# Gate logits of the last three chunks by three-operand instructions with a sum on VectorE

## The chip, the cores and the metric

The kernel runs on one core of a Trainium2 chip. Its time is the device time of one execution in microseconds (us), the median of several runs. TensorE multiplies matrices and transposes, VectorE and ScalarE work element by element on 128 partitions, GpSimd (POOL) does the same more slowly, and the sync engine (SP) only issues transfers. The engines run side by side and meet at semaphores; each works off its own list in order. SBUF is the memory on the core, PSUM the banks that TensorE writes into, DRAM lies outside.

## The reference, cut to what matters

An attention block gives x (2304 tokens of 512 numbers). A dense layer with a clipped quadratic follows, and then a routed layer: the tokens are given to 8 experts by their logits, each expert multiplies its 288 tokens by its own two matrices.

```python
h = x @ w_in                                   # 2304 x 512 @ 512 x 2048
g = np.where(h >= 1, h, np.where(h <= -1, 0.0, (h + 1) ** 2 / 4))
y = g @ w_out                                  # 2304 x 2048 @ 2048 x 512
logits = y @ w_gate                            # 2304 x 512 @ 512 x 8
order = np.argsort(-logits.flatten())          # tokens go to experts, best logit first, 288 each
out[mask] = np.maximum(y[mask] @ w1[e], 0.0) @ w2[e]
```

## The kernel before

The dense layer works in 9 chunks of 256 tokens (`CT`, `CHUNKS`), numbered 0 to 8. Chunks 0 to 5 (`MIXED` is 5) are mixed with attention units, chunks 6, 7 and 8 hold the dense layer alone. On VectorE, TensorE, ScalarE and SP chunks 6 and 7 are one hardware loop, chunk 8 stands by itself.

A chunk is written out by hand as steps s = 0 to 18 (`STEPS` is 19), the same on each engine (`pe_chunk`, `act_chunk`, `dve_chunk`):

- TensorE: in steps 0 to 15 h(s), 12 matmuls of 256 columns into one of two PSUM banks `H` (L570); from step 3 on Y(s-3), 6 matmuls of 512 columns that add to y (L581). So steps 0, 1 and 2 hold an h alone, and steps 16, 17 and 18 hold Y(13), Y(14), Y(15) alone. All these matmuls carry the line of their helper, L520. h(s) waits until ScalarE has emptied the bank of h(s-2) (`r_ready`), Y(f) waits for `glo_ready`, the last piece of g(f).
- VectorE, in step s: clip h(s) (L654), add up g(s-1) (L659), take the rest of g(s-2) after rounding (L663), which is what Y(s-2) waits for. In step 16 it also takes the rest of the next chunk's x in four instructions (L609), and after the last step it copies the second half of y out of PSUM (L677).
- ScalarE: from h(s) the part above 1 (L627) and the square (L628), the rounding of g(s-1) (L634), in step 16 the rounding of the next x (L604), and the copy of the first half of y (L645).

The logits of chunk c-1 are made in chunk c. In step 0 TensorE transposes y in 8 pieces (L528), ScalarE and VectorE copy the transposed halves to SBUF (L540, L544), in step 1 TensorE makes 8 matmuls of 8 columns with the gate's weights (L535, recorded as 16), and VectorE copies 128 x 16 logits out (L548). The logits of chunk 8 are made after the last step in the same way.

SP issues in chunk 5: the store of the last attention unit's x, `load_x(5)` with the x of chunk 6 (L788), then the stores of y, which wait for `y0_out` and `y1_out` at the end of the chunk (L793). After chunk 8 the experts begin with a chain on VectorE that sorts the logits.

Of the kernel before, what the change touches and what calls it, by code (L numbers as in the profile page):

```python
# [9 lines left out]
ALU = mybir.AluOpType  # L10
# [19 lines left out]
N, DM = B * S, HEADS * D  # L30
# [76 lines left out]
def dense_layers(nc, sem, PS, bank, ident, logits, con, made, qf, kf, vf, w_in, w_out, w_gate, xt_dram, y_dram):  # L107

    ctx = ExitStack()
    with ctx:  # L110
        def sb(name, shape, dt=F32):
            return ctx.enter_context(nc.sbuf_tensor(name, shape, dt))
# [16 lines left out]
        kn_odd = scratch[0:TP, 3, 0:2 * TJ * D].rearrange("p (j h d) -> p j h d", h=2, j=TJ)  # L129
        vw = [sb(f"vw{b}", [128, NB, D]) for b in range(2)]  # L130
# [4 lines left out]
        qT = sb("qT", [128, QP])  # L135
        kT = sb("kT", [128, S])
        qdT = sb("qdT", [128, SD])
        kdT = sb("kdT", [128, SD])
        mask = sb("mask", [128, G, KB])
        P = sb("P", [128, G, 2, KB])  # L140
        Pd = sb("Pd", [DP, 2, 2, SD])
        pT = sb("pT", [128, G, 128])
        pdT = sb("pdT", [DP, 2, 2, SD])
# [4 lines left out]
        rdend = sb("rdend", [DP, 2, 2])  # L148
        od = sb("od", [128, SD])
        xT = sb("xT", [128, S])  # L150

# [35 lines left out]
        y_turned, yT0_ready, yT1_ready = sem("y_turned"), sem("yT0_ready"), sem("yT1_ready")  # L187
        lg_ready, lg_out = sem("lg_ready"), sem("lg_out")

        def rows(h):  # L190
# [339 lines left out]

        def pe_logits(pe, c):
            for t in range(YT):
                pe.wait_ge((yT0_ready, yT1_ready)[t], c + 1)
# [4 lines left out]
        def act_yT(act, c):  # L538
            act.wait_ge(y_turned, YT * c + 1)
            act.activation(yT[:, 0, :, :].rearrange("p k m -> p (k m)"), A[0][:, :], ACT.Copy).then_inc(yT0_ready, 1)  # L540

        def dve_yT(dve, c):
            dve.wait_ge(y_turned, YT * c + 2)
            dve.tensor_copy(yT[:, 1, :, :].rearrange("p k m -> p (k m)"), A[1][:, :]).then_inc(yT1_ready, 1)  # L544

        def dve_logits(dve, c):
            dve.wait_ge(lg_ready, c + 1)
            dve.tensor_copy(logits[:, ds(YT * c, YT), :].rearrange("p a e -> p (a e)"), A[2][:, 0:YT * E]).then_inc(lg_out, 1)  # L548
# [10 lines left out]

        def pe_chunk(pe, c, units, first=False, last=False):  # L560
            n = 2 * c + EARLY + 1
            for s in range(FC if last else STEPS):
# [11 lines left out]
                if f >= 0:  # L574
# [10 lines left out]
                    if f < FC - 1:  # L585
                        r.then_inc(g_used, 1)
                if s == 0 and not first:
                    if units:
                        pe.wait_ge(xT_ready, n + 1)
                    pe_turn_y(pe, c)  # L590
                if s == 1 and not first:
                    if units:
                        pe.wait_ge(od_ready, n + 1)
                    pe_logits(pe, c)
                    if units:
                        pe.wait_ge(lg_out, c + 1)
# [22 lines left out]

        def act_chunk(act, c, units, first=False, more=True):  # L620
            for s in range(STEPS):
                if first and s == FIRST_PLAN[0]["turn_p"]:
                    act_units(act, c, units, s)
                if s < FC:
                    act.wait_ge(c_ready, FC * c + s + 1)
                    act.wait_ge(g_ready, FC * c + s + 1)
                    act.activation(r_sb[:, s % 2, :], H[s % 2][:, 0:CT], ACT.Relu, bias=minus[:, :]).then_inc(r_ready, 1)  # L627
                    act.activation(c_sb[:, s % 2, :], c_sb[:, s % 2, :], ACT.Square, bias=half[:, :], scale=0.5).then_inc(q_ready, 1)  # L628
                f = s - 1
                if 0 <= f < FC:  # L630
                    act.wait_ge(g_ready, FC * c + f + 3)
                    if f >= RING:
                        act.wait_ge(g_used, (FC - 1) * c + f - RING + 1)
                    act.activation(g[0][:, f % RING, :], g_sb[:, f % 2, :], ACT.Copy).then_inc(ghi_ready, 1)  # L634
                if s == 0 and not first:
# [11 lines left out]
        def dve_chunk(dve, c, units, first=False, more=True):  # L647
            for s in range(STEPS):
# [16 lines left out]
                if s == 0 and not first:  # L665
                    dve_yT(dve, c)
                if s == 1 and not first:
# [35 lines left out]
        with nc.Block() as block:  # L703
            @block.sync
            def _(sp):
# [189 lines left out]
            def _(act):  # L895
# [34 lines left out]
                with act.Fori(MIXED + 1, CHUNKS - 1) as c:  # L930
                    act_chunk(act, c, [])
                act_chunk(act, CHUNKS - 1, [], more=False)
                act_yT(act, CHUNKS)

            @block.vector
            def _(dve):
# [42 lines left out]
                dve_yT(dve, CHUNKS)  # L979
                dve_logits(dve, CHUNKS)  # L980

            @block.tensor
            def _(pe):
# [31 lines left out]
                with pe.Fori(MIXED + 1, CHUNKS - 1) as c:  # L1015
                    pe_chunk(pe, c, [])
                pe_chunk(pe, CHUNKS - 1, [], last=True)
                pe_turn_y(pe, CHUNKS)
                pe_logits(pe, CHUNKS)


# [711 lines left out]
```

## Time and profile before

| | us |
|---|---|
| median of 3 runs | 884.99 |
| lowest and highest | 881.09, 885.32 |
| the profiled execution | 886.55 |
| its span, first to last instruction | 884.8 |
| TensorE busy | 833.3 (94%) |
| VectorE busy | 520.7 (59%) |
| ScalarE busy | 407.8 (46%) |

The span is what the engines' instructions cover, the execution's own time is 1.75 us more. TensorE is busy in nearly all of the span, but a share of busy time doesn't tell what an edit is worth: that is read from the stretches in which the edited instructions lie. Times of single instructions below are their starts, in us from the span's start.

### The profile page before, as it was taken

How to read it: one execution, taken by the hardware profiler on the slowest of the kernel's cores; microseconds unless marked ns; L12 is line 12 of the kernel's file. 1: busy time of each engine (PE TensorE's matmuls, PEld its weight loads, DVE VectorE, ACT ScalarE, POOL GpSimd, SP SyncE). 2: the span in 40 equal slices, each digit the busy share in tenths (PEclk: the TensorE clock that was granted, in tenths of full speed). 3: DMA queues.
4: the chain of work that ended last, by engine and by line, in shares of the span. 5: the costliest groups of instructions: out<-in, count | busy, mean ns of one | idle time of the engine just before them, and what ended most of it. 6: DMA issues, size and time to landing. Idle time of an engine off the chain costs nothing. (4 is left out here: it accounts for less than half of the span.)

```text
span 884.8 us, 21102 instructions
## 1 busy us (share of the span) xinstructions
PE 833.3 (94%) x7658; PEld 755.2 (85%) x7658; DVE 520.7 (59%) x1424; ACT 407.8 (46%) x1006; POOL 320.5 (36%) x331
## 2 busy tenths in 40 slices
PE   7879999999999999999999999939999999999995
PEld 5667879888888898898898989839999999999995
DVE  4768856656756656664534444367766766766620
ACT  4656554445535534444444444403454454454461
POOL 5651122202202211220000000007676786787782
PEclk9979999999999989999999999967999999999998
DMA  9965521320321222201101000006625615616511
GB/s 208 256 165 149 140 67 41 94 72 20 92 79 41 65 77 73 51 35 38 49 1 49 0 24 1 8 17 218 217 63 185 226 53 206 222 48 216 201 54 44
DMA packets 99302, 85.49 MB, mean 97 GB/s; under 512 B 63665, under 2 KB 71857, under 8 KB 99249
## 3 DMA queue, kind: packets, MB, share of 16 engines
q1 hardware_dynamic: 93808, 74.74, 29.0%
q0 software_dynamic: 3072, 9.44, 3.6%
q10 hardware_dynamic: 2368, 0.59, 0.4%
q8 instruction: 34, 0.56, 0.3%
q14 instruction: 20, 0.16, 0.1%
HBM read 70.60 MB, written 14.16 MB: 96 GB/s over the span
## 5 line engine op out<-in xcount | busy, mean ns | idle before, releaser
L520 PE MATMUL PS<-xs,W 128*128 128x256 f32 x1728 | 239.7, 290 | 1.3 <-DVE xT L430 1.3
L520 PEld LDWEIGHTS PS<-xs,W 128*128 128x128 f32 x1728 | 228.3, 194 | 12.6 <-issue 3.5
L520 PE MATMUL PS<-W,g 128*128 128x512 f32 x864 | 223.6, 396 | 5.1 <-DVE g L663 4.3
L520 PEld LDWEIGHTS PS<-W,g 128*128 128x128 f32 x864 | 152.5, 188 | 36.5 <-DVE g L663 8.2
L627 ACT ACTIVATE scratch<-PS,minus 128x256 f32<-128x256 f32 x144 | 68.2, 474 | 221.7 <-DVE scratch L654 221.7
L654 DVE TENSOR_SCALAR scratch<-PS 128x256 f32<-128x256 f32 x144 | 61.0, 424 | 119.8 <-PE PS L520 119.3
L439 POOL TENSOR_TENSOR P<-P,top 128x640 f32<-128x640 f32 x11 | 13.9, 1260 | 243.6 <-DVE top L389 243.6
L1533 POOL TENSOR_TENSOR w1s<-w1r,w1s 128x512 fp32r<-128x512 f32 x64 | 80.8, 1286 | 28.5 <-ACT w1s L1421 28.2
L1328 PE MATMUL PS<-ehs,w2s 128*128 128x288 f32 x256 | 80.8, 316 | 0.0
L1328 PE MATMUL PS<-exs,w1s 128*128 128x288 f32 x256 | 80.4, 314 | 0.3 <-DVE exs L1479 0.3
L663 DVE TENSOR_TENSOR g<-g_sb,g 128x256 fp32r<-128x256 f32 x144 | 77.8, 540 | 0.1
L1329 PE MATMUL PS<-ehs,w2s 128*128 128x288 f32 x256 | 75.5, 295 | 0.0
L1329 PE MATMUL PS<-exs,w1s 128*128 128x288 f32 x256 | 75.5, 295 | 0.0
L1330 PE MATMUL PS<-ehs,w2s 128*128 128x288 f32 x256 | 75.3, 294 | 0.0
L1330 PE MATMUL PS<-exs,w1s 128*128 128x288 f32 x256 | 75.2, 294 | 0.0
L1565 POOL TENSOR_TENSOR w2s<-w2r,w2s 128x512 fp32r<-128x512 f32 x56 | 71.7, 1293 | 7.8 <-ACT w2s L1459 7.3
L628 ACT ACTIVATE scratch<-scratch,half 128x256 f32<-128x256 f32 x144 | 72.0, 500 | 0.0
L659 DVE TENSOR_TENSOR g_sb<-scratch 128x256 f32<-128x256 f32 x144 | 65.3, 454 | 1.2 <-ACT scratch L628 1.1
L1610 POOL MEMSET full<- 128x8 bf16 x1 | 0.1, 109 | 178.9 <-POOLq L703 178.9
L634 ACT ACTIVATE g<-g_sb 128x256 fp32r<-128x256 f32 x144 | 58.6, 407 | 2.3 <-DVE g_sb L659 2.2
L1455 ACT ACTIVATE ehs<-PS 128x288 fp32r<-128x288 f32 x64 | 26.3, 411 | 55.8 <-PE PS L1330 55.6
L1328 PEld LDWEIGHTS PS<-exs,w1s 128*128 128x128 f32 x256 | 48.3, 189 | 0.9 <-POOL w1s L1533 0.4
(198 smaller groups left out, 1425.9 us busy)
## 6 DMA issues: line engine op xcount, KB each, us to landing
w1r<-in_moe_w SPq DMA_DIRECT2D x16, 1024.0 KB, 5.0
w2r<-in_moe_w SPq DMA_DIRECT2D x16, 1024.0 KB
vd<-in_v SPq DMA_DIRECT2D x16, 288.0 KB
xt<-xT SPq DMA_DIRECT2D x16, 288.0 KB, 2.2
y<-scratch SPq DMA_DIRECT2D x18, 256.0 KB, 2.1
vw<-in_v SPq DMA_DIRECT2D x34, 128.0 KB, 2.7
scratch<-in_moe_w_in SPq DMA_DIRECT2D x8, 512.0 KB, 5.9
scratch<-in_moe_w_out SPq DMA_DIRECT2D x8, 512.0 KB, 5.2
```

Source lines behind the costliest of these rows:

```text
L520: r = pe.matmul(psum, wsel(w[i]), xsel(x[j]), start=first and t == 0, stop=last and t == 2)
L627: act.activation(r_sb[:, s % 2, :], H[s % 2][:, 0:CT], ACT.Relu, bias=minus[:, :]).then_inc(r_ready, 1)
L628: act.activation(c_sb[:, s % 2, :], c_sb[:, s % 2, :], ACT.Square, bias=half[:, :], scale=0.5).then_inc(q_ready, 1)
L634: act.activation(g[0][:, f % RING, :], g_sb[:, f % 2, :], ACT.Copy).then_inc(ghi_ready, 1)
L654: dve.tensor_scalar(c_sb[:, s % 2, :], H[s % 2][:, 0:CT], -1.0, 1.0, ALU.max, ALU.min).then_inc(c_ready, 1)
L659: dve.tensor_tensor(g_sb[:, f % 2, :], c_sb[:, f % 2, :], r_sb[:, f % 2, :], ALU.add).then_inc(g_ready, 1)
L663: dve.tensor_tensor(g[1][:, f % RING, :], g_sb[:, f % 2, :], g[0][:, f % RING, :].bitcast(F32), ALU.subtract).then_inc(glo_ready, 1)
L1328: pe.matmul(psum, wh, xh, start=first, stop=False)
L1329: pe.matmul(psum, wh, xl, start=False, stop=False)
L1330: return pe.matmul(psum, wl, xh, start=False, stop=last)
L1533: pool.tensor_tensor(w1s[1][:, :, c], w1r[:, :, c], w1s[0][:, :, c].bitcast(F32), ALU.subtract).then_inc(w1_lo, 1)
L1565: pool.tensor_tensor(w2s[1][:, f, :], w2r[:, f, :], w2s[0][:, f, :].bitcast(F32), ALU.subtract).then_inc(w2_lo, 1)
```

## The change

For the logits of chunks 5, 6 and 7, which are made in chunks 6, 7 and 8, TensorE's transposes and products fall away, with the copies of ScalarE and VectorE that belong to them. In their place VectorE runs 16 three-operand instructions per chunk, one for each half of the tokens and each expert: a 128 x 512 piece of y (tokens on partitions) times that expert's weights, which stand on all 128 partitions, with the sum over the 512 written to one column of `logits`. The products themselves go to `unread`. Each waits for the one before it (`unread_free`). In chunks 6 and 7 there is one at the end of each of steps 1 to 16. In chunk 8 they stand in steps 1 to 12, two of them in steps 1, 4, 7 and 10. The last is followed on VectorE by a wait for its end and a signal to ScalarE, which now waits for `lg_out` before it overwrites the first half of y.

The weights get there in two transfers that SP issues behind `load_x(5)`: one turns `w_gate` (512 x 8 in DRAM) to 8 x 512, element by element, into the last rows of `y_dram`, the other copies these 16 KB to all 128 partitions (2 MB). The 16 KB on each partition lie where attention kept its tiles: these are now parts of one tile `kept`, in another order. The stores of y of chunk 5 stand behind the first transfer's wait on SP. On VectorE chunks 6 and 7 are written out and no longer a loop. The logits of chunk 8 are made as before.

```diff
+        def dve_wide_logits(dve, c, s, each):
+            for i in range(YT * E):
+                t, e = i // E, i % E
+                if s != 1 + i * each // (YT * E):
+                    continue
+                if e == 0:
+                    dve.wait_ge((y0_out, y1_out)[t], c + 1)
+                if i == 0:
+                    dve.wait_ge(gate_wide, 32)
+                k = (c - MIXED - 1) * YT * E + i
+                if k:
+                    dve.wait_ge(unread_free, k)
+                x = dve.scalar_tensor_tensor(unread, y_sb[:, t, :], 1.0, wide_gate[:, e, :], ALU.mult, ALU.mult,
+                                             accum_out=logits[:, YT * c + t, e:e + 1]).then_inc(unread_free, 1)
+                if i == YT * E - 1:
+                    dve.wait_ge(unread_free, k + 1)
+                    dve.sem_inc(lg_out, 1)
...
-                if s == 0 and not first:
+                if s == 0 and not first and not wide:
                     if units:
                         pe.wait_ge(xT_ready, n + 1)
                     pe_turn_y(pe, c)
-                if s == 1 and not first:
+                if s == 1 and not first and not wide:
                     if units:
                         pe.wait_ge(od_ready, n + 1)
                     pe_logits(pe, c)
...
             act.wait_ge(y_ready, YT * c + 1)
+            if wide:
+                act.wait_ge(lg_out, c + 1)
             act.wait_ge(y_stored, 16 * YT * c + 16)
...
+                if wide:
+                    dve_wide_logits(dve, c, s, FC if more else FC - 4)
                 if s == FC and more:
                     dve_split_x(dve, c + 1)
...
                 load_x(MIXED)
-                store_y(MIXED)
+                sp.dma_start(y_dram[N - E:N, :], w_gate.rearrange("m e -> e m"), allow_slow_non_contiguous=True).then_inc(gate_wide, 16)
                 for b in range(2):
                     sp.wait_ge(vw_loaded[b], VLOADS * (UNITS // 2 + 1 - b))
+                sp.wait_ge(gate_wide, 16)
+                turned = y_dram[N - E:N, :]
+                sp.dma_start(kept[:, 0:DM * E], bass.AP(turned.tensor, turned.offset, [[0, 128], [1, DM * E]])).then_inc(gate_wide, 16)
+                store_y(MIXED)
...
-                with dve.Fori(MIXED + 1, CHUNKS - 1) as c:
-                    dve_chunk(dve, c, [])
-                dve_chunk(dve, CHUNKS - 1, [], more=False)
+                for c in range(MIXED + 1, CHUNKS - 1):
+                    dve_chunk(dve, c, [], wide=True)
+                dve_chunk(dve, CHUNKS - 1, [], more=False, wide=True)
```

How VectorE's list reads at the start of chunk 8, before (from the clip of h(0) on):

```order
L654 TENSOR_SCALAR scratch<-PS 128x256 [waits g_ready,h_ready]
L544 COPY scratch<-PS 128x512 [waits y_turned]
L654 TENSOR_SCALAR scratch<-PS 128x256 [waits g_ready,h_ready]
L659 TENSOR_TENSOR g_sb<-scratch 128x256 [waits glo_ready,q_ready]
L548 COPY logits<-PS 128x16 [waits lg_ready]
L654 TENSOR_SCALAR scratch<-PS 128x256 [waits g_ready,h_ready]
L659 TENSOR_TENSOR g_sb<-scratch 128x256 [waits glo_ready,q_ready]
```

and with the change, where `kept` holds both the weights and `unread`, L690 is the clip, L695 the sum and L699 the rest:

```order
L690 TENSOR_SCALAR scratch<-PS 128x256 [waits g_ready,h_ready] x2
L695 TENSOR_TENSOR g_sb<-scratch 128x256 [waits glo_ready,q_ready]
L573 SCALAR_TENSOR_TENSOR kept,logits<-scratch,kept 128x512 [waits unread_free,gate_wide,y0_out]
L573 SCALAR_TENSOR_TENSOR kept,logits<-scratch,kept 128x512 [waits unread_free]
L690 TENSOR_SCALAR scratch<-PS 128x256 [waits g_ready,h_ready]
L695 TENSOR_TENSOR g_sb<-scratch 128x256 [waits glo_ready,q_ready]
L699 TENSOR_TENSOR g<-g_sb,g 128x256 [waits ghi_ready]
```

Two copies went, and two long instructions now stand between the sum of g(0) and the clip of h(2). In chunks 6 and 7 it is one.

The end of chunk 7 on VectorE, from the rest of g(13) on, before (L608 are register instructions of the loop, and four L609 follow one another):

```order
L663 TENSOR_TENSOR g<-g_sb,g 128x256 [waits ghi_ready]
L659 TENSOR_TENSOR g_sb<-scratch 128x256 [waits glo_ready,q_ready]
L663 TENSOR_TENSOR g<-g_sb,g 128x256 [waits ghi_ready]
L608 ISA
L609 TENSOR_TENSOR xs<-scratch,xs 128x256 [waits xs_hi]
```

and with the change:

```order
L699 TENSOR_TENSOR g<-g_sb,g 128x256 [waits ghi_ready]
L573 SCALAR_TENSOR_TENSOR kept,logits<-scratch,kept 128x512 [waits unread_free]
L695 TENSOR_TENSOR g_sb<-scratch 128x256 [waits glo_ready,q_ready]
L699 TENSOR_TENSOR g<-g_sb,g 128x256 [waits ghi_ready]
L573 SCALAR_TENSOR_TENSOR kept,logits<-scratch,kept 128x512 [waits unread_free]
L643 TENSOR_TENSOR xs<-scratch,xs 128x256 [waits unread_free,xs_hi]
L643 TENSOR_TENSOR xs<-scratch,xs 128x256 [waits xs_hi] x3
L699 TENSOR_TENSOR g<-g_sb,g 128x256 [waits ghi_ready]
```

Two of the new instructions stand ahead of the last L699, the rest of g(15), and the split of x waits for the second of them to end.

## Rows read from the trace of the kernel before

**Rows 1.** Window of chunk 7: PE, PEld, DVE, ACT, POOL busy; PEclk, DMA share, GB/s.

```profile
478.65:527.03 48.38, 48.08 (x313) 43.56 (x312) 20.55 (x55) 21.26 (x55) 0.00 (x0) 1.00 0.06 22
```

**Rows 2.** Waits, 430 to 580 us: total us, times, longest.

```profile
DVE scratch L654 <- PE PS L520: 70.3, 47, 1.7
PEld PS L520 <- DVE g L663: 2.7, 6, 0.7
```

**Rows 3.** Timeline of one steady step of chunk 6: start, duration, engine, line.

```profile
441.60 1.54 PE L520 MATMUL PS<-W,g 128*128 128x512 f32 x6
441.80 0.42 DVE L654 TENSOR_SCALAR scratch<-PS 128x256 f32<-128x256 f32 x1 [1.74 <-PE PS L520]
...
442.25 0.47 ACT L627 ACTIVATE scratch<-PS,minus 128x256 f32<-128x256 f32 x1 [1.65 <-DVE scratch L654]
442.47 0.42 DVE L663 TENSOR_TENSOR g<-g_sb,g 128x256 fp32r<-128x256 f32 x1
...
442.98 1.59 PE L520 MATMUL PS<-xs,W 128*128 128x256 f32 x12
...
444.60 0.43 DVE L654 TENSOR_SCALAR scratch<-PS 128x256 f32<-128x256 f32 x1 [1.72 <-PE PS L520]
```

**Rows 4.** Timeline of the start of chunk 7, TensorE.

```profile
478.65 1.61 PE L520 MATMUL PS<-xs,W 128*128 128x256 f32 x12
480.09 1.04 PE L528 MATMUL PS<-ident,scratch 128*128 128x128 f32 x8
480.88 1.67 PE L520 MATMUL PS<-xs,W 128*128 128x256 f32 x12
482.40 1.85 PE L535 MATMUL PS<-wgate,scratch 128*128 128x8 f32 x16
484.10 3.12 PE L520 MATMUL PS<-xs,W 128*128 128x256 f32 x24
487.06 1.56 PE L520 MATMUL PS<-W,g 128*128 128x512 f32 x6
```

**Rows 5.** Timeline of the end of chunk 7, VectorE, and TensorE's Y(15).

```profile
521.72 0.42 DVE L663 TENSOR_TENSOR g<-g_sb,g 128x256 fp32r<-128x256 f32 x1
...
522.41 0.43 DVE L659 TENSOR_TENSOR g_sb<-scratch 128x256 f32<-128x256 f32 x1 [0.27 <-ACT scratch L628]
522.75 0.42 DVE L663 TENSOR_TENSOR g<-g_sb,g 128x256 fp32r<-128x256 f32 x1
...
523.70 1.44 DVE L609 TENSOR_TENSOR xs<-scratch,xs 128x256 fp32r<-128x256 f32 x4 [0.54 <-ACT xs L604]
525.05 0.42 DVE L663 TENSOR_TENSOR g<-g_sb,g 128x256 fp32r<-128x256 f32 x1
...
525.53 1.67 PE L520 MATMUL PS<-W,g 128*128 128x512 f32 x6 [0.30 <-DVE g L663]
```

**Rows 6.** VectorE's groups by line and shape: busy us, mean ns of one.

```profile
L1491 DVE SCALAR_TENSOR_TENSOR ehs<-PS,ehs 128x288 fp32r<-128x288 f32 x64 | 29.0, 455 | 19.9 <-ACT ehs L1455 13.0 <-issue 4.7
...
L1138 DVE TENSOR_TENSOR over<-PS,thr 128x512 bf16<-128x512 f32 x2 | 1.4, 680 | 0.0
...
L1207 DVE CAST rows<-PS 128x1 bf16<-128x1 f32 x8 | 1.2, 151 | 0.0
```

**Rows 7.** Timeline: SP's last transfer inside chunk 5, and TensorE's start of chunk 6.

```profile
409.24 0.40 SPq L788 DMA_DIRECT2D scratch<-xt  x1
...
430.35 1.61 PE L520 MATMUL PS<-xs,W 128*128 128x256 f32 x12
```

**Rows 8.** DMA issues, whole span: KB each, median us to landing.

```profile
w1r<-in_moe_w SPq DMA_DIRECT2D x16, 1024.0 KB, 5.0
...
scratch<-in_moe_w_in SPq DMA_DIRECT2D x8, 512.0 KB, 5.9
...
scratch<-xt SPq DMA_DIRECT2D x8, 512.0 KB, 4.1
```

**Rows 9.** SP's DMA queue, 344 to 350 us: packets, MB, share of 16 engines.

```profile
q1 hardware_dynamic: 1488, 0.62, 36.6%
```

**Rows 10.** The same queue over the whole span.

```profile
q1 hardware_dynamic: 93808, 74.74, 29.0%
```

More of the change, by code:

```diff
@@ L129, in dense_layers, with part @@
         kn_odd = scratch[0:TP, 3, 0:2 * TJ * D].rearrange("p (j h d) -> p j h d", h=2, j=TJ)
-        vw = [sb(f"vw{b}", [128, NB, D]) for b in range(2)]
+        kept = sb("kept", [128, 5056])
+        taken = [0]
+        def part(n):
+            taken[0] += n
+            return kept[:, taken[0] - n:taken[0]]
+        vw = [part(NB * D).rearrange("p (n d) -> p n d", d=D) for b in range(2)]
         vd = sb("vd", [DP, 2, 2, FACTOR, D])
@@ L134, in dense_layers @@
         QP = QB * (NB - 1) + KB
[L135 to L140, printed above, removed]
+        P = part(G * 2 * KB).rearrange("p (g h k) -> p g h k", g=G, h=2)
+        pT = part(G * 128).rearrange("p (g q) -> p g q", g=G)
+        xT = part(S)
+        kT = part(S)
+        qT = part(QP)
+        qdT = part(SD)
+        kdT = part(SD)
+        od = part(SD)
+        mask = part(G * KB).rearrange("p (g k) -> p g k", g=G)
+        wide_gate = kept[:, 0:DM * E].rearrange("p (e m) -> p e m", e=E)
+        unread = kept[:, DM * E:DM * E + DM]
         Pd = sb("Pd", [DP, 2, 2, SD])
-        pT = sb("pT", [128, G, 128])
         pdT = sb("pdT", [DP, 2, 2, SD])
@@ L148, in dense_layers @@
         rdend = sb("rdend", [DP, 2, 2])
-        od = sb("od", [128, SD])
-        xT = sb("xT", [128, S])
         y_sb = scratch[:, 0, :].rearrange("p (t m) -> p t m", t=YT)
@@ L188, in dense_layers @@
         lg_ready, lg_out = sem("lg_ready"), sem("lg_out")
+        gate_wide, unread_free = sem("gate_wide"), sem("unread_free")
         def rows(h):
@@ L529, in pe_turn_y, with pe_logits @@
                 r.then_inc(y_turned, 1)
-        def pe_logits(pe, c):
+        def pe_logits(pe, c, k=None):
+            k = c if k is None else k
             for t in range(YT):
-                pe.wait_ge((yT0_ready, yT1_ready)[t], c + 1)
+                pe.wait_ge((yT0_ready, yT1_ready)[t], k + 1)
                 for kk in range(KC):
@@ L536, in pe_logits, with act_yT, dve_yT, dve_logits @@
             r.then_inc(lg_ready, 1)
-        def act_yT(act, c):
-            act.wait_ge(y_turned, YT * c + 1)
+        def act_yT(act, c, k=None):
+            k = c if k is None else k
+            act.wait_ge(y_turned, YT * k + 1)
             act.activation(yT[:, 0, :, :].rearrange("p k m -> p (k m)"), A[0][:, :], ACT.Copy).then_inc(yT0_ready, 1)
-        def dve_yT(dve, c):
-            dve.wait_ge(y_turned, YT * c + 2)
+        def dve_yT(dve, c, k=None):
+            k = c if k is None else k
+            dve.wait_ge(y_turned, YT * k + 2)
             dve.tensor_copy(yT[:, 1, :, :].rearrange("p k m -> p (k m)"), A[1][:, :]).then_inc(yT1_ready, 1)
-        def dve_logits(dve, c):
-            dve.wait_ge(lg_ready, c + 1)
+        def dve_wide_logits(dve, c, s, each):
[15 more added lines that the diff above has]
+                    dve.sem_inc(lg_out, 1)
+        def dve_logits(dve, c, k=None):
+            k = c if k is None else k
+            dve.wait_ge(lg_ready, k + 1)
             dve.tensor_copy(logits[:, ds(YT * c, YT), :].rearrange("p a e -> p (a e)"), A[2][:, 0:YT * E]).then_inc(lg_out, 1)
@@ L558, in pe_last_products, with pe_chunk @@
                 r.then_inc(y_ready, 1)
-        def pe_chunk(pe, c, units, first=False, last=False):
+        def pe_chunk(pe, c, units, first=False, last=False, wide=False):
             n = 2 * c + EARLY + 1
@@ L618, in rest_of_first_x, with act_chunk @@
             eng.tensor_tensor(xs[1][:, n, :], xT[:, 0:CT], xs[0][:, n, :].bitcast(F32), ALU.subtract).then_inc(xs_lo, 1)
-        def act_chunk(act, c, units, first=False, more=True):
+        def act_chunk(act, c, units, first=False, more=True, wide=False):
             for s in range(STEPS):
@@ L634, in act_chunk @@
                     act.activation(g[0][:, f % RING, :], g_sb[:, f % 2, :], ACT.Copy).then_inc(ghi_ready, 1)
-                if s == 0 and not first:
+                if s == 0 and not first and not wide:
                     act_yT(act, c)
@@ L643, in act_chunk, with dve_chunk @@
             act.wait_ge(y_ready, YT * c + 1)
+            if wide:
+                act.wait_ge(lg_out, c + 1)
             act.wait_ge(y_stored, 16 * YT * c + 16)
             act.activation(y_sb[:, 0, :], Y[0][:, :], ACT.Copy).then_inc(y0_out, 1)
-        def dve_chunk(dve, c, units, first=False, more=True):
+        def dve_chunk(dve, c, units, first=False, more=True, wide=False):
             for s in range(STEPS):
@@ L664, in dve_chunk @@
                                       ALU.subtract).then_inc(glo_ready, 1)
-                if s == 0 and not first:
+                if s == 0 and not first and not wide:
                     dve_yT(dve, c)
-                if s == 1 and not first:
+                if s == 1 and not first and not wide:
                     dve_logits(dve, c)
+                if wide:
+                    dve_wide_logits(dve, c, s, FC if more else FC - 4)
                 if s == FC and more:
@@ L930, in _ @@
                 with act.Fori(MIXED + 1, CHUNKS - 1) as c:
-                    act_chunk(act, c, [])
-                act_chunk(act, CHUNKS - 1, [], more=False)
-                act_yT(act, CHUNKS)
+                    act_chunk(act, c, [], wide=True)
+                act_chunk(act, CHUNKS - 1, [], more=False, wide=True)
+                act_yT(act, CHUNKS, MIXED + 1)
             @block.vector
@@ L975, in _ @@
                     dve.tensor_copy(there, con[name][tuple([slice(None)] * len(con[name].shape))])
-                with dve.Fori(MIXED + 1, CHUNKS - 1) as c:
-                    dve_chunk(dve, c, [])
-                dve_chunk(dve, CHUNKS - 1, [], more=False)
-                dve_yT(dve, CHUNKS)
-                dve_logits(dve, CHUNKS)
+                for c in range(MIXED + 1, CHUNKS - 1):
+                    dve_chunk(dve, c, [], wide=True)
+                dve_chunk(dve, CHUNKS - 1, [], more=False, wide=True)
+                dve_yT(dve, CHUNKS, MIXED + 1)
+                dve_logits(dve, CHUNKS, MIXED + 1)
             @block.tensor
@@ L1015, in _ @@
                 with pe.Fori(MIXED + 1, CHUNKS - 1) as c:
-                    pe_chunk(pe, c, [])
-                pe_chunk(pe, CHUNKS - 1, [], last=True)
+                    pe_chunk(pe, c, [], wide=True)
+                pe_chunk(pe, CHUNKS - 1, [], last=True, wide=True)
                 pe_turn_y(pe, CHUNKS)
-                pe_logits(pe, CHUNKS)
+                pe_logits(pe, CHUNKS, MIXED + 1)
 def experts(nc, sem, bank, ident, logits, con, made, w1, w2, y_dram, out):
```

## The prediction

> **What bounds the kernel now.** I read the windows first. In chunk 7, as in 6 and 8, TensorE is busy 48.08 of 48.38 us at the full granted clock (1.00, 2.4 GHz), VectorE 20.55, and the transfers are nearly idle [rows 1]. The list of waits agrees: VectorE waits 70.3 us for TensorE, at most 1.7 at a time, and TensorE's weight loads wait 2.7 us for VectorE's L663 [rows 2]. So here TensorE sets the time and work taken off it counts, unless VectorE, which feeds it, becomes late. Where it can is read from the timeline. In a steady step TensorE's Y starts at 441.60, its h at 442.98, and VectorE's next clip follows the last by 2.80 us, after an idle time of 1.72 [rows 3]. The two ends of a chunk are tighter. At its start four h run before the first Y: 8.41 us from 478.65 to 487.06 [rows 4]. At its end Y(15) has already waited for VectorE, 0.30 us [rows 5].
>
> **Removed from TensorE.** Rows 4 hold the removed work in place: transposes from 480.09, logits from 482.40. An h takes 1.44 us (478.65 to 480.09), in the steady step 1.42 (442.98 to 444.40, which is 0.20 before the clip that follows it) [rows 3, 4]. Four h back to back are 5.72 us. So Y(0) could start 8.41 - 5.72 = 2.69 us earlier. The starts of chunks 6 and 8 have the same length, so it is 3 x 2.69 = **8.07 us** if everything that h and Y wait for is there. The copies L540, L544, L548 go too; ScalarE and VectorE have idle time beside them, so I count nothing for them.
>
> Does ScalarE hold up the h? A clip starts 0.20 us after its h ends, ScalarE's L627 0.45 after the clip, and takes 0.47 [rows 3]. h(0) ends at 1.43 us from the chunk's start, so its bank is free at 1.43 + 0.20 + 0.45 + 0.47 = 2.55, and h(2) wants it at 2.86. It doesn't hold.
>
> **Added on VectorE: the length W of one new instruction.** No row shows a 128x512 three-operand instruction with a sum. The nearest are 680 ns for two operands of 512, 455 ns for three operands of 288 without a sum, and 151 ns for about the shortest instruction there is [rows 6]. If the sum costs nothing, W is 0.68, the lower bound; it can't be below, since 512 elements pass in any case. If a short instruction follows that writes the sum out, W is 0.68 + 0.15 = 0.83 and with the wait for the one before about **0.85**, which I take. The upper bound is two passes, 1.36.
>
> The Trainium skill has a rule on this: "Vector Engine (DVE) Microarchitecture Reference", section 7, says that this instruction shape runs at half throughput with two SBUF sources that aren't bf16, as both read ports are taken and none is left for the accumulator. That is this case; by it W would be at the upper bound. No row here shows it.
>
> **In the steady steps** it is hidden: 0.85, even 1.36, fits in the 1.72 us that VectorE idles, since it stands behind L663 and ahead of a clip that waits for TensorE anyway. The doubled steps of chunk 8 need 1.70 and just fit [rows 3].
>
> **At the start of a chunk.** Times from h(0)'s start. Clip(1) starts at 2.86 + 0.20 = 3.06. Clip and sum take 0.67 start to start (441.80 to 442.47 [rows 3]), so the new instruction starts at 3.73 and ends at 4.58. Clip(2) would start at 4.49. Then 0.67 + 0.42 until the rest of g(0) is done, and 0.06 until TensorE starts (525.47 to 525.53 [rows 5]): Y(0) at 4.58 + 1.15 = 5.73 against 5.72. Free in chunks 6 and 7. In chunk 8 two stand there: 3.73 + 1.70 + 1.15 = 6.58, a cost of **0.86**.
>
> **At the end of chunks 6 and 7.** In rows 5 the rest of g(13) starts at 521.72, so the first new one runs from 522.05 to 522.90. The sum moves from 522.41 to 522.90, the rest of g(14) to 523.24. The second new one runs from 523.57 to 524.42, and the split of x waits for its end, 524.48 instead of 523.70: 0.78 late. The four splits keep their length, so the rest of g(15), which stands behind them, and Y(15), which waits for it, are 0.78 late. Twice: **1.56**. Chunk 8 has no such place, its last new one stands in step 12.
>
> **The two transfers.** SP issues the turn behind the x of chunk 6, at about 409.7; x was issued at 409.24 and lands 4.1 us later, at 413.3 [rows 7, 8]. The turn moves 4096 elements of 4 B, 256 on each of 16 engines. In a stretch with mostly 256 B packets 1488 of them took 36.6% of 16 engines over 6 us, 23.6 ns each [rows 9]: 6.0 us. A fixed part comes from 4.1 us for 512 KB and 5.0 for 1 MB: 3.2 us, and 1.8 us per MB [rows 8]. So it lands at about 422.5. The copy of 2 MB is 6.8 us by that slope, 10.0 as twice 1 MB; I take 8: 430.5. VectorE wants it at 430.35 + 3.73 = 434.1 [rows 7], so 3.6 us are spare and I count **nothing**. Below nothing isn't possible, nobody else waits for it. From above: the mean over all packets of the queue is 29.0% of 16 x 884.8 us over 93808 = 43.8 ns, 11.2 us instead of 6.0 [rows 10]; and the worst 512 KB kind takes 5.9 us, four times that is 23.6 for the copy [rows 8]. Once late, each us costs one: clip(2) stands behind the waiting instruction on VectorE, and h(4) and Y(0) behind that. SP's stores of y stand behind the turn alone and are wanted only at the chunk's end. Writing VectorE's loop out and moving the attention tiles change no transfer size and no instruction; I count nothing.
>
> **Sum.** 8.07 - 0.86 - 1.56 = 5.65, less 0.02 at two starts: 5.6 us. From the profiled execution's 886.55 (span 884.8 and 1.75 around it) that is 880.95. The median of the runs is 1.56 lower, 884.99, so the **forecast is 879.4**.
>
> With W at 0.68, chunk 8's start costs 3.73 + 1.36 + 1.15 - 5.72 = 0.52 and each end 0.43: a gain of 6.7, 878.3.
>
> **Rivals.**
> *Two passes per instruction.* W = 1.36. Starts of chunks 6 and 7: 3.73 + 1.36 + 1.15 - 5.72 = 0.52 each, chunk 8's 1.88. Each end: sum at 523.41, second instruction 524.08 to 525.44, split at 525.50, 1.80 late. 8.07 - 1.04 - 1.88 - 3.60 = 1.55: 883.4. For it: nothing in the rows; against it: three operands of 288 at 455 ns pass one element per step like the two-operand rows.
> *The weights come late: the other side.* All 16 engines read the same 16 KB, and no transfer of the trace does that. If the copy takes 23.6 us, it lands at 446.1, 12.0 late: 884.99 - 5.6 + 12.0 = 891.4. It decides from 11.6 us on, where the stall begins; from 17.2 us (122 GB/s) on the kernel is slower than before. For it: the x load beside and single elements in DRAM, which no row has; against it: 1 MB loads in 5.0 us [rows 8]. A mild form, with 2 to 8 us of stall, gives 881 to 887.
> For that mechanism there is a measured case in the Trainium skill, "DMA: Bandwidth & Descriptors", section on latency and other measured facts: copies of 128 partitions x 16 KiB whose rows lie a large power of two apart run at 103 GB/s. A pitch of zero isn't among its cases; at 103 GB/s the copy would take 20.4 us and the time be 888.2.
> *The starts don't close up.* Something else than TensorE holds the first steps, ScalarE's order for instance, and half of the 8.07 goes: gain 1.6, 883.4.
>
> **How the numbers follow.** Forecast 0.53, two passes 0.15, starts that don't close up 0.08, weights mildly late 0.14, weights late by more 0.10. The predicted time is the first's, 879.4. The range reaches from the lower bound of W less the spread of the runs, 877.5, to the cases around 883.4 and part of the mild stall: 886.0. 0.5% of the time, 4.4 us, is about what a measurement of this kernel can tell from no change: of the forecast's 0.53 nearly all lies beyond it, of the mild stall a little: faster 0.50. Slower needs a copy of over 21.6 us: 0.12 with the slow turn. The rest, 0.38, is the same.
>
> **What would show it.** Starts of chunks: Y(0) 5.7 us after h(0) in 6 and 7, 6.6 in 8. The new instruction's duration, 0.68 to 0.85. Ends: Y(15)'s wait up from 0.30 to about 1.0. VectorE's first new instruction waiting for no DMA. A wait of VectorE for `kept` by a DMA at 434, or a length near 1.3, would make the prediction wrong.

## The result

| | before | changed |
|---|---|---|
| median of 5 runs, us | 883.79 | 900.99 |
| lowest and highest | 881.09, 885.32 | 900.46, 904.94 |
| the profiled execution | 886.55 | 904.94 |
| its span | 884.8 | 903.2 |

The changed kernel is slower: the ratio, worked out over all runs and not from the two medians, is 1.021, with a 95% interval of 1.0183 to 1.0236, which is clear of 1 but leaves open whether the loss is above or below 2%. The forecast was 879.4, the range ended at 886.0.

The list of waits of the changed kernel, from 428 to 600 us (total us, times, longest one), answers to [rows 2]:

```profile
ACT scratch L661 <- DVE scratch L690: 95.6, 48, 24.7
DVE scratch L690 <- PE PS L531: 45.4, 41, 3.4
PE PS L531 <- DVE g L699: 26.4, 5, 24.3
DVE kept L573 <- DMA kept<-y: 24.5, 1, 24.5
```

L690 and L699 are the clip and the rest, L654 and L663 before. VectorE waited once for 24.5 us, for the copy of the weights to all partitions, and TensorE waited 24.3 of these behind it. The transfers on SP tell why. A transfer lands when its last byte is written; here that is read from the issue of the next one, which waits for it. The timeline of SP answers to [rows 7]:

```profile
407.08 0.40 SPq L826 DMA_DIRECT2D scratch<-xt  x1
407.54 0.83 SPq L864 DMA_DIRECT2D y<-in_moe_w_gate  x1
447.96 0.35 SPq L869 DMA_DIRECT2D kept<-y  x1
448.37 0.89 SPq L831 DMA_DIRECT2D y<-scratch  x2
```

The turn of the weights (L864) is issued at 407.54. The copy (L869) waits for it and is issued at 447.96: the turn took **40.4 us**, where the sum had 12.8 with the load of x ahead of it. The copy then took 8.6 us, and the first new instruction started at 456.54:

```profile
456.54 0.69 DVE L573 SCALAR_TENSOR_TENSOR kept<-scratch,kept 128x512 f32<-128x512 f32 x1 [24.50 <-DMA kept<-y]
457.15 0.08 DVE L573 DVE_READ_ACCUMULATOR kept<-scratch,kept 128x1 f32 x1
457.15 0.42 DVE L690 TENSOR_SCALAR scratch<-PS 128x256 f32<-128x256 f32 x1
```

TensorE at the starts of chunks 6, 7 and 8, where [rows 4] had 8.41 us from h(0) to Y(0):

```profile
428.21 5.91 PE L531 MATMUL PS<-xs,W 128*128 128x256 f32 x48
458.37 2.92 PE L531 MATMUL PS<-W,g 128*128 128x512 f32 x6 [24.26 <-DVE g L699]
461.09 2.76 PE L531 MATMUL PS<-xs,W 128*128 128x256 f32 x12
463.65 1.68 PE L531 MATMUL PS<-W,g 128*128 128x512 f32 x6
...
501.35 5.91 PE L531 MATMUL PS<-xs,W 128*128 128x256 f32 x48
507.09 1.64 PE L531 MATMUL PS<-W,g 128*128 128x512 f32 x6
...
547.55 5.91 PE L531 MATMUL PS<-xs,W 128*128 128x256 f32 x48
553.77 1.65 PE L531 MATMUL PS<-W,g 128*128 128x512 f32 x6 [0.32 <-DVE g L699]
```

In chunk 7 the four h run without a gap and Y(0) comes 5.74 us after h(0), in chunk 8 after 6.22. In chunk 6 Y(0) comes after 30.16. And the blocks behind the stall are slow: Y(0) takes 2.72 us, where a Y takes 1.38, and h(4) takes 2.56 instead of 1.42. The windows of the stall and of what follows show the clock (columns as in [rows 1]):

```profile
440.00:457.00 17.00, 0.00 (x0) 0.00 (x0) 0.46 (x1) 0.00 (x0) 0.00 (x0) 0.50 0.49 153
458.30:463.00 4.70, 4.63 (x15) 4.05 (x16) 2.17 (x7) 1.66 (x5) 0.00 (x0) 0.50 0.03 10
```

The granted clock was 0.50, that is 1.2 GHz, with TensorE idle, and stayed there for the first blocks behind it.

The starts of ScalarE's copies of y mark the ends of chunks, so the difference between two of them is a chunk's length. Chunk by chunk (all from the profiled executions):

| kernel | chunk 5 | chunk 6 | chunk 7 | chunk 8 |
|---|---|---|---|---|
| before | 55.92 | 48.38 | 48.38 | 46.58 |
| changed | 55.09 | 73.22 | 46.20 | 44.72 |

Of the 18.4 us between the spans, chunk 6 gives +24.84, chunks 7 and 8 give -2.18 and -1.86, what lies ahead of chunk 6 gives -2.15 and what lies behind chunk 8 -0.25. The -2.15 is no gain of the change: the start of chunk 6 lies between 423.4 and 429.9 us in the profiled executions of all kernels below but one (the turn issued earlier), the one of before being the latest. So chunks 7 and 8 show about the expected gain, and chunk 6 lost more than ten times what one of them gained.

### The profile page after: what moved, and what is told of

Read it like the earlier page. It is cut to its first block and busy times, and to the rows that moved or that the text cites. A ratio compares the mean times of both kernels' runs of the same rounds, so it can differ in the third digit from the quotient of the medians.

```text
span 903.2 us, 21005 instructions
## 1 busy us (share of the span) xinstructions
PE 824.7 (91%) x7586; PEld 744.7 (82%) x7586; DVE 545.9 (60%) x1514; ACT 406.2 (45%) x1003; POOL 321.9 (36%) x331
## 5 line engine op out<-in xcount | busy, mean ns | idle before, releaser
L531 PE MATMUL PS<-xs,W 128*128 128x256 f32 x1728 | 233.1, 285 | 1.3 <-DVE kept L441 1.3
L531 PEld LDWEIGHTS PS<-xs,W 128*128 128x128 f32 x1728 | 222.7, 190 | 12.6 <-issue 3.5
L690 DVE TENSOR_SCALAR scratch<-PS 128x256 f32<-128x256 f32 x144 | 60.9, 423 | 91.4 <-PE PS L531 90.9
L450 POOL TENSOR_TENSOR kept<-kept,top 128x640 f32<-128x640 f32 x11 | 13.9, 1261 | 239.7 <-DVE top L400 239.7
L699 DVE TENSOR_TENSOR g<-g_sb,g 128x256 fp32r<-128x256 f32 x144 | 77.8, 540 | 0.1
L695 DVE TENSOR_TENSOR g_sb<-scratch 128x256 f32<-128x256 f32 x144 | 65.4, 454 | 0.8 <-ACT scratch L662 0.7
L1497 ACT ACTIVATE ehs<-PS 128x288 fp32r<-128x288 f32 x64 | 26.3, 411 | 55.3 <-PE PS L1372 55.1
```

What stands on the lines that cost most here:

```text
L531: r = pe.matmul(psum, wsel(w[i]), xsel(x[j]), start=first and t == 0, stop=last and t == 2)
L690: dve.tensor_scalar(c_sb[:, s % 2, :], H[s % 2][:, 0:CT], -1.0, 1.0, ALU.max, ALU.min).then_inc(c_ready, 1)
L695: dve.tensor_tensor(g_sb[:, f % 2, :], c_sb[:, f % 2, :], r_sb[:, f % 2, :], ALU.add).then_inc(g_ready, 1)
```

## The experiments

Two theories stood against each other. Mine now: the loss is the lateness of the turn alone, and the price lies in moving single elements of 4 B to DRAM. The rivals: the loss or a part of it comes from the new instructions, the moved tiles or the transfers' traffic; or the turn is slow for another reason, its place in the queue for instance. Each kernel that was timed was timed beside runs of the kernel before on the same chip. Four were run once, for the trace alone: turned into SBUF, singles from SBUF, half the elements, the source's order. Their landings are single measurements. Chunk lengths are the better measure: equal code repeats to 0.1 us in chunks 6 to 8 (chunk 5 takes 55.1 or 56.0), while the median of the kernel before moved between 881.2 and 883.8 from one set of runs to the next, and single runs of it between 878.8 and 888.7.

### No turn at all

```diff
-                sp.dma_start(y_dram[N - E:N, :], w_gate.rearrange("m e -> e m"), ...)
...
-                sp.wait_ge(gate_wide, 16)
-                turned = y_dram[N - E:N, :]
+                turned = w_gate
...
-        wide_gate = kept[:, 0:DM * E].rearrange("p (e m) -> p e m", e=E)
+        wide_gate = kept[:, 0:DM * E].rearrange("p (m e) -> p e m", e=E)
```

> The turn is left out: the gate's weights are copied to all partitions as they stand in DRAM, and VectorE reads an expert's weights with a step of 8 elements. Theory (the turn's price alone made the loss): the weights are there long before VectorE wants them, no stall, the starts of chunks take 5.73, 5.73 and 6.2 us and the ends 0.47 us more than before, a gain of 8.07 - 0.5 - 0.94 = 6.6 us: about 877.2. Rival (the new instructions or the moved tiles cost time too): no gain, 884 or more. If the step of 8 slows the reading, the new instruction is longer than 0.69 us and the starts and ends show it.

Measured 881.24 against 882.01, ratio 0.999 (0.9967 to 1.0014); the 877.2 of the theory was missed by 4 us. The stall is gone, but so is most of the gain, as the last sentence of the expectation allowed. The instructions of L573, least, median and greatest ns:

```profile
L573 DVE SCALAR_TENSOR_TENSOR kept<-scratch,kept x48: 1148/1183/1245, 428.1 to 553.5; 128x512 f32<-128x512 f32 x48
```

In the changed kernel they are 684/686/693 ns. Reading one operand with a step of 8 elements made them 0.5 us longer. It shows where that hurts (TensorE, the end of chunk 6 and the start of chunk 7):

```profile
467.50 1.65 PE L531 MATMUL PS<-W,g 128*128 128x512 f32 x6 [0.18 <-DVE g L699]
470.49 1.67 PE L531 MATMUL PS<-W,g 128*128 128x512 f32 x6 [1.34 <-DVE g L699]
472.00 5.92 PE L531 MATMUL PS<-xs,W 128*128 128x256 f32 x48
478.07 1.64 PE L531 MATMUL PS<-W,g 128*128 128x512 f32 x6 [0.15 <-DVE g L699]
```

Y(15) waits 1.34 us for VectorE, against 0.30 before. Chunks 6 to 8 take 47.73, 47.64 and 45.70: a gain of 2.27 us, of which the median shows 0.8. This is close to the prediction's rival with two passes (W of 1.36, gain 1.55), reached by another cause. At the start of chunk 8, where two of them stand, Y(0) comes 7.23 us after h(0). The stall's cause is confirmed as the late weights; the size of the gain was not tested yet.

### The same turn, issued 30 us earlier

```diff
+                sp.dma_start(y_dram[N - E:N, :], w_gate.rearrange("m e -> e m"), ...)
                 store_next_x(UNITS - 1)
                 sp.wait_ge(xT_stored, 16 * UNITS + 16)
                 load_x(MIXED)
-                sp.dma_start(y_dram[N - E:N, :], w_gate.rearrange("m e -> e m"), ...)
```

> The changed kernel with the same turn issued about 30 us earlier, ahead of the store of the last attention unit's x. Theory: it takes its 40 us again (374 to 414), the copy lands at about 423, VectorE doesn't wait, about 877.2. The x of chunk 6 stands behind it in the same queue and lands at about 416, wanted at 424.5. Rival (the turn is slow only because it stands behind the load of x, or SP holds it): it lands within 15 us of its issue. Rival (something else in chunk 6 stalls VectorE): the time stays at 901.

Measured 883.08 against 882.01, ratio 1.0012 (0.9991 to 1.0033). Chunks 6 to 8 take 46.33, 46.23 and 44.71: the whole stall is gone and these chunks gain 6.07 us. But chunk 5 takes 62.71 instead of 55 to 56. There TensorE stops in the middle of a block of matmuls:

```profile
401.87 0.90 PE L324 MATMUL PS<-kept 64*64 64x58 f32 x22
405.75 1.22 PE L324 MATMUL PS<-kept 64*64 64x58 f32 x18 [2.97 <-issue]
```

These 40 matmuls have no wait between them and ran without a gap in the kernel before. The profile names no releaser ("issue"). VectorE stopped too: its next clip started at 405.80 after 6.03 us without work, although the h that it reads had been done since about 400.4. TensorE's granted clock was 0.50 behind the stop, and from the first of the 40 matmuls to the start of the second h behind them it took 10.56 us (401.87 to 412.43) against 4.86 before (403.90 to 408.76). That is 5.7 of the 6.8 us that chunk 5 lost against the kernel before, 3.0 for the stop and the rest for the slow clock. The DMA engines were 0.89 busy from 381 to 401 us with nearly nothing moved (1 GB/s), and the profile lists DMA queues of the kind "instruction", so instructions that came late would fit a stop of two engines; it was not shown. So the forecast of 877 was wrong here, since I had priced the turn's traffic at nothing for others.

### The transfers alone

```diff
-                    pe_chunk(pe, c, [], wide=True)
+                    pe_chunk(pe, c, [])
...
-                    act_chunk(act, c, [], wide=True)
+                    act_chunk(act, c, [])
...
-                    dve_chunk(dve, c, [], wide=True)
+                    dve_chunk(dve, c, [])
```

(and the same for chunk 8 and the counts of the last logits).

> The changed kernel with the logits made as before on TensorE: both transfers run, nobody waits for the weights. Theory: the transfers hurt only who waits for them, 883.8, and the turn again lands 40 us after its issue. Rival (4096 small packets and 2 MB slow the x loads or the stores of y and so the dense layer): slower than 886.

Measured 884.24 against 882.01, ratio 1.0035 (1.0003 to 1.0066), with single runs up to 891. Chunks 5 to 8 take 56.00, 48.37, 48.31 and 46.60, as before. The turn is issued at 403.25 and the copy behind it at 448.27, 45.0 us. So neither the traffic in this place nor the moved tiles nor VectorE's written-out loop cost these chunks anything. The median is 2.2 us above before's and the interval just leaves out 1; the profiled execution doesn't show where, so a small cost elsewhere stays open.

### Turned into SBUF

The transfers alone, with the elements turned into 128 x 32 of SBUF and stored from there in runs of 128 B:

```diff
-                sp.dma_start(y_dram[N - E:N, :], w_gate.rearrange("m e -> e m"), ...)
+                sp.dma_start(kept[:, 0:32].rearrange("p j -> p j"), w_gate.rearrange("(a j) e -> e a j", j=32), ...)
+                sp.wait_ge(gate_wide, 16)
...
+                sp.dma_start(bass.AP(rows_t.tensor, rows_t.offset, [[32, 128], [1, 32]]), kept[:, 0:32]).then_inc(gate_wide, 16)
```

> As the kernel with the transfers alone, but the 4096 elements are turned into SBUF (128 partitions x 32) and then stored to DRAM in runs of 128 B. If the price of an element lies in writing 4 B to DRAM, the turn lands within 12 us; if it lies in reading single elements from DRAM, it takes about 40 us again. Time 883 to 886 by either.

SP's timeline, where L864 is the turn, L867 the store and L872 the copy:

```profile
405.69 0.72 SPq L864 DMA_DIRECT2D kept<-in_moe_w_gate  x1
412.94 0.34 SPq L867 DMA_DIRECT2D y<-kept  x1
414.43 0.35 SPq L872 DMA_DIRECT2D kept<-y  x1
```

The turn landed after 7.25 us, the load of x ahead of it included. The reads are the same 4096 singles of DRAM, 32 B apart, in the same order. So reading them is cheap when they go to SBUF, and the price is on the side of the writes to DRAM. The queue's rows say the same, first 412 to 420 us of the changed kernel, then 408 to 412 us of this one (packets, MB, share of 16 engines):

```profile
q1 hardware_dynamic: 819, 0.00, 97.3%
```

```profile
q1 hardware_dynamic: 4316, 0.22, 72.0%
```

That is 0.973 x 16 x 8 us / 819 = 152 ns a packet against 0.72 x 16 x 4 / 4316 = 10.7 ns. Over the turn's whole stretch in the changed kernel, 412 to 448 us, it is 3001 packets at a share of 61.5%, 118 ns each. The share falls from 97.7% (up to 428 us) to 32.6% (436 to 440) and 5.7% (440 to 444), so a part of the engines was done long before the landing, and the last ones set the 40.4 us.

### Singles from SBUF to DRAM

```diff
-                sp.dma_start(y_dram[N - E:N, :], w_gate.rearrange("m e -> e m"), ...)
+                sp.wait_ge(gate_loaded, 16)
+                for kk in range(KC):
+                    sp.dma_start(y_dram[N - E:N, kk * 128:(kk + 1) * 128].rearrange("e p -> p e"), wgate[:, kk, :], ...)
...
-                sp.wait_ge(gate_wide, 16)
+                sp.wait_ge(gate_wide, 64)
```

> As the kernel with the transfers alone, but the 4096 elements are read from the gate's weights in SBUF and written singly to DRAM, elements that follow one another in a run of the source 2 KB apart. If writing 4 B to DRAM costs the time, whatever lies next to it, the last lands 30 to 45 us after the first issue, as in the change; if the cost came from neighbouring elements written one after the other, or from single reads of DRAM, it lands within 15 us.

The first was issued at 403.88, the copy behind the last at 424.02: 20.1 us. That is between the two expectations and decides neither: half the price, with writes 2 KB apart.

### Half the elements

```diff
-                sp.dma_start(y_dram[N - E:N, :], w_gate.rearrange("m e -> e m"), ...)
+                sp.dma_start(y_dram[N - E:N - E // 2, :], w_gate[:, 0:E // 2].rearrange("m e -> e m"), ...)
+                low = y_dram[N - E // 2:N, :]
+                sp.dma_start(bass.AP(low.tensor, low.offset, [[128, 16], [1, 128]]), bass.AP(w_gate.tensor, w_gate.offset, [[128, 16], [1, 128]])).then_inc(gate_wide, 16)
```

> As the kernel with the transfers alone, but only four experts' weights are turned in DRAM (2048 elements), and the other four rows are filled with 8 KB copied as it stands. If each element has its price, the turn lands in about half of the 40 to 45 us, 20 to 23; if a fixed time dominates, it stays near 40.

The turn was issued at 406.08 and the copy at 435.94: 29.9 us, neither half nor the same. But the copy waits for both transfers, and issuing the second one, the 8 KB, kept SP for 20.03 us (from 406.95), so this isn't the landing of the turn alone. The DMA share from 412 to 428 us was 0.46, in the changed kernel 0.98 over the same stretch, as if half of the 16 engines had worked. If so, each of them had 256 elements in both kernels and this run doesn't test the price of an element. It is inconclusive.

### The source's order

The transfers alone, the same 4096 singles from DRAM to DRAM, but written in the source's order:

```diff
-                sp.dma_start(y_dram[N - E:N, :], w_gate.rearrange("m e -> e m"), ...)
+                sp.dma_start(y_dram[N - E:N, :].rearrange("e m -> m e"), w_gate, ...)
```

> As the kernel with the transfers alone, with the same 4096 single elements from DRAM to DRAM, but in the source's order: reads follow one another in memory, writes are 2 KB apart, as in the kernel that turned from SBUF (20 us). If the change's 40 us came from writing neighbours one after the other, it lands after about 20 us; if from going from DRAM to DRAM, after about 40.

```profile
405.68 1.74 SPq L864 DMA_DIRECT2D y<-in_moe_w_gate  x1
417.49 0.35 SPq L869 DMA_DIRECT2D kept<-y  x1
```

It landed after 11.8 us, against 40.4 to 45.0 for the same elements in the other order, and from 408 to 412 us 3283 packets took 59.7% of the engines' time, 11.6 ns each. What costs the time is not single elements as such, as my theory had it, and not DRAM to DRAM, but their order. The edit changes the order of the reads with that of the writes. The old order of reads was cheap into SBUF, so what fits all but one of the runs is that singles written to DRAM next to each other, one after the other, are dear; that reads 32 B apart and writes to DRAM are slow only together is not excluded by a run. Why the four transfers from SBUF took 20.1 us with writes 2 KB apart stays open.

### The change with one line altered

> The changed kernel with one line altered: the turn writes the same 4096 elements in the source's order, so that writes which follow one another lie 2 KB apart. Theory (the 40 us came from single elements written to DRAM beside each other): the turn lands about 12 us after its issue, the copy at about 426, VectorE doesn't wait, chunks 6, 7 and 8 take 46.3, 46.2 and 44.7 us, and the median is 6 us below the one of before. Rival (the turn in this order is fast only by chance, or the small packets hurt when VectorE's new instructions run): chunk 6 takes over 48 us.

The edit is the one above, in the changed kernel. Measured 877.64 against 881.21, ratio 0.9947 (0.9926 to 0.9967). The turn was issued at 408.94 and the copy at 421.28, 12.3 us. Chunks 6 to 8 take 46.24, 46.23 and 44.71, 6.16 us less than before. The medians lie 3.6 us apart and not 6; the interval of the ratio, 2.9 to 6.5 us, holds the gain of the chunks.

### The change with the turn by way of SBUF

> The changed kernel, but the elements are turned into SBUF, stored to DRAM in runs of 128 B and copied from there to all partitions; VectorE's instructions as in the change. Theory (the whole loss was the turn's writes to DRAM): the copy lands before 425, VectorE doesn't wait, chunks 6, 7 and 8 (between ScalarE's copies of y) take 46.3, 46.2 and 44.7 us instead of 48.4, 48.4 and 46.6, together 6.1 us less, so the median is 6 us below the one of before on the same chip. Rival (the gain of the last chunks comes back somewhere else): the three chunks are shorter but the median is within 3 us of before.

Measured 878.52 against 883.68, ratio 0.9948 (0.9928 to 0.9968). Chunks 6 to 8 take 46.25, 46.22 and 44.70, 6.17 us less than before; the median is 5.2 less, and the interval of the ratio is 2.8 to 6.4 us. Two ways to get the weights in time give the same chunks. Together with the changed kernel's 7 and 8 this settles what the change's arithmetic is worth in these chunks: 6.2 us. The whole kernel's time shows 4.6 and 4.7 of it by the ratios.

### The same, with the instructions in steps 1 to 14

```diff
-                if s != 1 + i * each // (YT * E):
+                if s != (1, 2, 3, 4, 5, 5, 6, 7, 8, 9, 9, 10, 11, 12, 13, 14)[i]:
```

> As the kernel with the turn by way of SBUF, but VectorE's 16 new instructions stand in steps 1 to 14 of each of the three chunks, two of them in steps 5 and 9, none in 15 and 16 and one in step 1. Theory (an instruction costs where VectorE is late: 0.47 us at each of two ends, 0.5 at the start of chunk 8): 1.4 us less than with the steps of the change, chunk 6 and 7 at 45.8 and chunk 8 at 44.2. Rival (they are hidden everywhere): the same chunk times as with the steps of the change.

Measured **873.18** against 883.68, ratio 0.9892 (0.9864 to 0.992): the fastest kernel of the study. Chunks 6 to 8 take 45.81, 45.74 and 44.10, 1.52 us less than with the steps of the change. TensorE at the end of a chunk shows the cause, in the kernel before (chunk 6), in the changed one (chunk 6) and in this one (chunk 6):

```profile
472.47 4.37 PE L520 MATMUL PS<-W,g 128*128 128x512 f32 x18
477.15 1.66 PE L520 MATMUL PS<-W,g 128*128 128x512 f32 x6 [0.31 <-DVE g L663]
```

```profile
494.69 4.38 PE L531 MATMUL PS<-W,g 128*128 128x512 f32 x18
499.84 1.67 PE L531 MATMUL PS<-W,g 128*128 128x512 f32 x6 [0.77 <-DVE g L699]
```

```profile
464.35 4.37 PE L531 MATMUL PS<-W,g 128*128 128x512 f32 x18
469.02 1.65 PE L531 MATMUL PS<-W,g 128*128 128x512 f32 x6 [0.30 <-DVE g L699]
```

From Y(12) to Y(15) it is 4.67 us, as before (4.68); in the changed kernel it was 5.15. The chunks explain 7.7 us of the 10.5 between the medians; the interval of the ratio, 7.1 to 12.0 us, holds that.

### The copy held back by a known time

```diff
                 sp.wait_ge(gate_wide, 32)
+                sp.wait_ge(y0_out, MIXED + 2)
                 turned = y_dram[N - E:N, :]
```

> As the kernel with the turn by way of SBUF, but the copy to all partitions is held back until ScalarE has copied y of chunk 5. It is issued at about 425 instead of 412.5, lands at about 433.5, and VectorE wants it at about 428.5: 4.9 us late. Theory (each us of lateness costs one, and TensorE's clock stays up in so short an idle time): chunk 6 takes 46.25 + 4.9 = 51.2 us. Rival (the clock falls as it did behind the long stall, where the next four blocks took 2.6 us more): 52.5 to 54.

Measured 885.24 against 882.21, ratio 1.0026 (0.9999 to 1.0052). Chunk 6 takes 53.27, which is 7.0 more than with the copy in time:

```profile
427.72 5.91 PE L531 MATMUL PS<-xs,W 128*128 128x256 f32 x48
438.37 2.92 PE L531 MATMUL PS<-W,g 128*128 128x512 f32 x6 [4.74 <-DVE g L699]
441.10 2.44 PE L531 MATMUL PS<-xs,W 128*128 128x256 f32 x12
```

Y(0) comes 10.65 us after h(0), where with the copy in time it was 5.75: 4.9 us are the stall. The other 2.1 are the two blocks behind it, 5.00 us from 438.37 to 443.37 against 2.90, with a granted clock of 0.50 from 438.3 to 441.0. So my theory was right on the stall and the rival on the clock: lateness costs more than itself.

### The changed kernel again

> The changed kernel again, beside the held-back copy on the same chip: 901, and the turn lands 40 us after its issue as before. It shows how much the landing varies between runs: by the theory the time follows it one to one.

Measured 906.99 against 882.21, ratio 1.0289 (1.023 to 1.0348), 6 us above the 901 expected. In the one execution that was traced (906.02) the turn was issued at 405.49 and the copy at 448.62, 43.1 us instead of 40.4. VectorE waited 27.5 us instead of 24.5, and chunk 6 took 76.50 instead of 73.22. In these two traces the chunk follows the landing; why the turn lands later at one time than at another stays open.

## Why the prediction was wrong

**What bounds the kernel.** Right. With the weights in time, what TensorE lost in work came off the chunks, less what TensorE then waited for VectorE: 7.7 of 8.07 us with the instructions in steps 1 to 14, 6.2 with the steps of the change.

**Removed from TensorE.** Right: four h back to back and Y(0) after 5.74 us against 8.41 in [rows 4]; 5.73 was forecast for chunks 6 and 7.

**The length W.** The new instruction takes 686 ns and a second record, the read of the accumulator, 83 ns. What follows it without waiting for its end starts beside this read, 0.61 us after it began (456.54 to 457.15). What waits for its end starts later: the next new instruction after 0.73 us (551.29 to 552.02), the split of x after 0.83 (497.19 to 498.02). So W was over-sized at 0.85, by 0.24 us in most places and by 0.02 ahead of the split. A duration is not the distance to the next start; two starts of [rows 3] would have said so, 0.67 us for two instructions of 0.42. The rule of the Trainium skill ("Vector Engine (DVE) Microarchitecture Reference", section 7) that this shape runs at half throughput with two sources that aren't bf16 is not borne out: 686 ns for 512 elements is one element per step, as in the row of two operands [rows 6].

**Starts and ends.** Right in place, over-sized with W: chunk 8's start cost 6.22 - 5.72 = 0.50 against 0.86, an end 5.15 - 4.68 = 0.47 against 0.78. With the three distances above, the prediction's own sums give 0.50 and 0.46. The terms then add up to 8.07 - 0.50 - 0.94 = 6.6; measured were 6.2 with the weights in time, where the sum had 5.6. Of the 0.4 left, 0.3 lie in chunk 8: Y(0) to Y(12) takes 33.83 us against 33.69, and the last four blocks, Y(12) to Y(15), take 6.11 against 5.93, with a wait of 0.25 for VectorE that the kernel before hasn't. Its cause wasn't followed. That 5.6 was near 6.2 is in part luck, an over-sized W against a term that was missing.

**The two transfers.** Here it failed, in one term: the turn. I priced an element at 23.6 ns [rows 9], 6.0 us in all, and at 43.8 from above [rows 10]. From the turn's issue to its landing the sum had 12.8 us, and 18.0 with the bound from above; measured were 40.4, with 152 ns a packet from 412 to 420 us. The packets of rows 9 hold 417 B on the mean, those of rows 10 797 B. The text itself said that no row has single elements in DRAM, and yet took the mean of the queue as the bound from above. A mean over other packets is no bound. It was not the size of the element alone: written in the source's order, the same elements landed after 11.8 and 12.3 us, which the sum's 12.8 would have covered. The copy, where I had put the risk, took 8.6 us against 8. The fixed part of 3.2 us was measured by no run by itself.

**The rivals.** The late weights were a rival, with the price of one us per us and with its point of decision, but the lateness was laid to the copy and given 0.10. Its form came true through the other transfer: 24.5 us late against 12.0. And it lacked a term: the clock at 0.50 behind the stall, some 2.5 us more. The other two rivals didn't come true: the instruction takes 686 ns and not two passes, and the starts of chunks closed up to 5.74 us.

**Nothing else wanted by others.** The claim that the turn could harm nobody but who waits held in this place (transfers alone: chunks as before) and not 30 us earlier, where chunk 5 lost nearly 7 us. The median with the transfers alone was 2.2 us above, so for the whole kernel it isn't shown to be nothing.

## What to carry to other kernels

A transfer's price can go by how its writes follow one another, here 12 us or 40 for the same bytes: before elements are turned by DMA, look for a row with the same size and order of writes, and without one let the range end where the wait it feeds would hurt. Put extra work on an engine that feeds TensorE into steps where it idles, and keep it out of the first and last ones; here that was worth another 1.5 us for a changed list of step numbers. A stall of TensorE cost its length and then the slow clock behind it, here 2.1 to 2.7 us more for stalls of 3.0 to 24.3.

## What the runs showed of the hardware

- 4096 single elements of 4 B from DRAM to DRAM: 40.4, 43.1 and 45.0 us when elements next to each other are written one after the other, 11.8 and 12.3 us in the source's order, with the writes 2 KB apart; 6.9 to 7.3 us into SBUF. In each case 512 KB of x went ahead of them.
- A three-operand instruction with a sum, 128 x 512 fp32 from SBUF: 686 ns and 83 ns for the read of the sum. From its start it is 0.61 us to the start of the next instruction, 0.73 if that is one like it and waits for its end. With a step of 8 elements in one operand it takes 1183 ns.
- Behind an idle time of 4.74 us of TensorE the granted clock was 0.50, and the next two blocks took 2.1 us longer; behind 24.3 us it was 2.5 us in three blocks, and behind 2.97 us it was 0.50 as well.
- Reading the same 16 KB of DRAM into all 128 partitions took 8.6 us in the changed kernel, and 7.0 to 9.4 in the others whose landing is on record.
